# Attention in quarter tiles of the matmul array, placed between two down-projections, inside two fused MLPs

### What does this kernel compute?

```python
scores = scale * np.matmul(q_c, k_c.transpose(0, 1, 2, 4, 3))      # 64 x 64 per chunk and head
scores = scores - np.max(scores, axis=-1, keepdims=True)
attn = np.exp(scores)
attn = attn / (np.sum(attn, axis=-1, keepdims=True) + 1e-09)
out = np.matmul(attn, v_c)
x = np.ascontiguousarray(attn_out.transpose(0, 2, 1, 3)).reshape(B * S, H * D)
x = relu(x @ w_in)**2 @ w_out                                      # first MLP
x = g(x @ w_in_2) @ w_out_2        # g: h above 1, 0 below -1, (h+1)^2/4 between
```

### What was edited?

Six edits that go together:

- Head outputs and scores are computed in quarter tiles (64 rows by 64 columns of weights, 64 moving columns): 16 matmuls in place of 8 for each, none of them on zeros. The row half of the array decides the PSUM bank, so each of the two products lies over two banks, 256 columns in each.
- The banks of `s_ps`, `out_ps` and `h_ps` become one tensor `rest` of four banks. A visit at odd f writes the head outputs to `rest` 0 and 1 and the scores to 2 and 3 (at even f the other way round), and `rest` 1 and 2 are the two banks of `h_ps`. So heads wait for `hid_lo` of f-1 and scores for `hid_lo` of f.
- The visit moves: up(f), down(f-1), heads, scores, down(f), then up(f+1) (which now waits for `x_lo`), up(f+2) (which waits for `exped`), and down(f+1), whose matmuls are reordered so that those on the low part come last (`lo_last`). At the end of a tile this runs on into f = 0 and 1 of the next.
- ACT squares twice, once into `hid` high and once in PSUM, in place of square and cast; `hid_lo` also waits for the second.
- DVE's order: `turn_probs` and `find_max` come after the step's `hid_lo`; `copy_acc` at f = 0 comes ahead of the hidden chain on ACT and DVE in phase 0.
- PE's loop over tiles 2 to 5 is written out.

```diff
         acc = ps("acc", [P, KT, TILE])
-        h_ps = ps("h_ps", [P, 2, TILE])
-        s_ps = ps("scores_ps", [P, HP, P])
-        out_ps = ps("heads_out_ps", [P, HP, P])
+        rest = ps("heads_out_and_h_and_scores_ps", [P, 4, TILE])
+        h_ps = rest[:, 1:3, :]
+        out_ps = rest[:, 0, :].rearrange("p (hp n) -> p hp n", n=P)
+        s_ps = rest[:, 3, :].rearrange("p (hp n) -> p hp n", n=P)
...
+        def scores_at(f):
+
+            first = 0 if f % 2 == 0 else 2
+            return rest[:, first:first + 2, 0:TILE // 2].rearrange("p r (hp n) -> p r hp n", n=CHUNK)
+
+        def heads_out_at(f):
+
+            first = 2 if f % 2 == 0 else 0
+            return rest[:, first:first + 2, 0:TILE // 2].rearrange("p c (hp n) -> p c hp n", n=CHUNK)
...
-            def down(t, f, phase):
+            def down(t, f, phase, lo_last=False):
...
                 pe.wait_ge(hid_hi, s + 1)
-                pe.wait_ge(hid_lo, s + 1)
-                for j in range(KT):
-                    if f == 0 and past(t, 1):
+                if not lo_last:
+                    pe.wait_ge(hid_lo, s + 1)
+                both = ((HI, HI), (LO, HI), (HI, LO)) if phase == 0 else ((HI, HI), (HI, LO), (LO, HI))
+                for j, passes in ([(j, both[:2]) for j in range(KT)] + [(j, both[2:]) for j in range(KT)] if lo_last
+                                  else [(j, both) for j in range(KT)]):
+                    if f == 0 and past(t, 1) and both[0] in passes:
 
                         pe.wait_ge(acc_act if j % 2 == 0 else acc_dve, 2 * t - 1 + j // 2)
+                    if lo_last and j == 0 and both[2] in passes:
+                        pe.wait_ge(hid_lo, s + 1)
...
+            def heads_and_scores(t, f, g):
+
+
+                s, n = FT * t + f, GROUPS * (t + 1) + g
+                par = g % 2
+                pe.wait_ge(probs_turned, n + 1 - GROUPS)
+                pe.wait_ge(exped, n + 1)
+                pe.wait_ge(x_lo, n)
+                pe.wait_ge(hid_lo, s)
+                pe.wait_ge(v_loaded[par], V_DMAS * DMA * (n // 2 + 1))
+                heads = heads_out_at(f)
+                for hp in range(HP):
+                    for c in range(2):
+                        keys = slice(c * CHUNK, (c + 1) * CHUNK)
+                        for r in range(2):
+                            head = 2 * hp + r
+                            last = nc.tensor.matmul(heads[r * D:(r + 1) * D, c, hp, :], v_in[keys, par, head * D:(head + 1) * D],
+                                                    probs_diag[keys, head, keys], start=True, stop=True)
+                last.then_inc(headed, 1)
+                if ends(t, g + 1):
+                    return
+                pe.wait_ge(qk_turned, n + 2 - EARLY)
+                pe.wait_ge(hid_lo, s + 1)
+                scores = scores_at(f)
+                for hp in range(HP):
+                    for r in range(2):
+                        head_rows = slice(r * D, (r + 1) * D)
+                        for c in range(2):
+                            rows = slice(c * CHUNK, (c + 1) * CHUNK)
+                            last = nc.tensor.matmul(scores[rows, r, hp, :], qk_t[head_rows, hp, 0, rows],
+                                                    qk_t[head_rows, hp, 1 + r, rows], start=True, stop=True)
+                last.then_inc(scored, 1)
...
             def tile(t, par, phase, attends):
                 last = isinstance(t, int) and t == END - 1
+                after_visit = phase == 0 and past(t, 1)
+                visits = [f for f in range(FT) if attends and QUARTER - 1 in group_and_parts(t, f)[1]]
                 for f in range(FT):
+                    alone = f - 1 in visits or (f == 0 and after_visit)
+                    second = f - 2 in visits or (f == 1 and after_visit)
+                    done = GROUPS * (t + 1) + len([v for v in visits if v < f])
+                    if alone and f > 0:
+                        pe.wait_ge(x_lo, done)
+                    if second and done < NG:
+                        pe.wait_ge(exped, done + 1)
                     if (past(t, 1) or f >= 2) and not (last and f == FT - 1):
                         up(t, f, par, phase)
...
-                    g, parts = group_and_parts(t, f)
-                    if attends and QUARTER - 1 in parts:
-                        head_out(GROUPS * (t + 1) + g, g % 2)
-                        if not ends(t, g + 1):
-                            score(GROUPS * (t + 1) + g + 1)
-                    if f > 0:
-                        down(t, f - 1, phase)
+                    if alone:
+                        pass
+                    elif f > 0:
+                        down(t, f - 1, phase, lo_last=second)
                     elif past(t, 1):
                         before = 0 if isinstance(t, int) and t == TILES else phase
                         down(t - 1, FT - 1, before)
+                    if f in visits:
+                        heads_and_scores(t, f, group_and_parts(t, f)[0])
+                        down(t, f, phase)
...
-            tile(0, 0, 0, True)
-            tile(1, 1, 0, True)
-            with pe.Fori(2, LAST_A - 2, 2) as t:
-                tile(t, 0, 0, True)
-                tile(t + 1, 1, 0, True)
-            tile(LAST_A - 2, 0, 0, True)
-            tile(LAST_A - 1, 1, 0, True)
+            for t in range(LAST_A):
+                tile(t, t % 2, 0, True)
...
-            def exponentials(n, par):
+            def exponentials(n, par, f):
...
-                for head in range(H):
+                scores = scores_at(f)
+                for head in (*range(1 - f % 2, H, 2), *range(f % 2, H, 2)):
...
                         nc.scalar.activation(squares, squares, ACT.Relu).then_inc(relu_done, 1)
                         act.wait_ge(relu_done, s + 1)
+                        if past(s, 2):
+                            act.wait_ge(slice_used, s - 1)
+                        nc.scalar.activation(hid[:, half, HI, :], squares, ACT.Square).then_inc(hid_hi, 1)
                         nc.scalar.activation(squares, squares, ACT.Square).then_inc(raw_ready, 1)
...
-                    for r in (1, 2):
-                        if attends and r in parts:
-                            turn_probs(n, r - 1)
-                    if attends and 3 in parts and not ends(t, g + 1):
-                        find_max(n + 1, (g + 1) % 2)
...
                     dve.wait_ge(hid_hi, s + 1)
+                    if phase == 0:
+                        dve.wait_ge(raw_ready, s + 1)
...
+                    for r in (1, 2):
+                        if attends and r in parts:
+                            turn_probs(n, r - 1)
                     if attends and 3 in parts:
-                        x_in_lo(n, 1 - par, g)
+                        if not ends(t, g + 1):
+                            find_max(n + 1, (g + 1) % 2, f)
+                        heads_in_lo(n, 1 - par, g, f)
```

More of the change, by code:

```diff
@@ L174, in qk_of @@
             return qk_in[:, 0 if g in (0, 3) else 1, :, :]
+        def scores_at(f):
[4 more added lines that the diff above has]
+            return rest[:, first:first + 2, 0:TILE // 2].rearrange("p c (hp n) -> p c hp n", n=CHUNK)
         def out_ps_of(n):
-            return acc[:, 3, :].rearrange("p (hp n) -> p hp n", n=P) if spare(n) else out_ps[:]
+            return acc[:, 3, :].rearrange("p (hp n) -> p hp n", n=P) if spare(n) else out_ps
         block = ctx.enter_context(nc.Block())
@@ L449, in score @@
             def score(n):
[L450 to L457, removed]
+                pe.wait_ge(q_copied, n + 1)
+                pe.wait_ge(k_copied, n + 1)
+                if n > 0:
                     pe.wait_ge(shifted, n)
@@ L585, in exponentials @@
                 act.wait_ge(probs_turned, n - GROUPS)
-                for head in range(H):
+                scores = scores_at(f)
+                for head in (*range(1 - f % 2, H, 2), *range(f % 2, H, 2)):
                     pair, keys = head // 2, slice(head % 2 * CHUNK, (head % 2 + 1) * CHUNK)
-                    last = nc.scalar.activation(probs_of(n)[:, pair, keys], s_ps[:, pair, keys], ACT.Exp, scale=SCALE,
+                    last = nc.scalar.activation(probs_of(n)[:, pair, keys], scores[:, head % 2, pair, :], ACT.Exp, scale=SCALE,
                                                 bias=bias[:, par, head:head + 1], accum_out=total[:, par, head:head + 1])
@@ L618, in copy_turned, with copy_acc, heads_in_hi @@
                 last.then_inc(p_copied, 1)
+            def copy_acc(t):
+                if past(t, 2):
+                    act.wait_ge(stored, DMA * (t - 1))
+                for j in (0, 2):
+                    act.wait_ge(acc_done, (KT - 1) * (t - 1) + j + 1)
+                    nc.scalar.copy(stage[:, j, :], acc[:, j, :]).then_inc(acc_act, 1)
+            def heads_in_hi(n, half, g, f):
+                act.wait_ge(headed, n + 1)
```

(21 more changed lines are left out.)

49 lines of the change are left out of this document (20 added, 29 removed).

### What does the profiler show before the change?

The page is one execution under the profiler, slowest core; times in us unless marked ns, Lnnn a source line. Parts: engine busy times, 40 slices in busy tenths (PEclk is TensorE's granted clock), DMA queues, the critical chain, the costliest instruction groups (busy, mean ns, idle before and its releaser), DMA issues.

```text
span 1667.4 us, 22419 instructions
## 1 busy us (share of the span) xinstructions
PE 1659.9 (100%) x8346; PEld 1372.2 (82%) x8346; DVE 870.3 (52%) x1628; ACT 605.6 (36%) x1409; POOL 130.1 (8%) x138
## 2 busy tenths in 40 slices
PE   9999999999999999999999999999999999999999
PEld 8888888887888888888888888888888888888887
DVE  6776666665666676664123444444444444344433
ACT  5554444444434443443553222222222222222222
POOL 5640000000000000000571000000000000000000
PEclk9999999999999999999999999999999999999999
DMA  9522121111212121210331010101010101010000
GB/s 185 136 74 57 39 64 38 45 39 28 70 26 64 39 56 28 61 29 26 120 95 63 1 51 0 51 0 50 0 50 0 50 0 50 0 38 13 13 14 26
DMA packets 126646, 74.59 MB, mean 45 GB/s; under 512 B 115552, under 2 KB 115552, under 8 KB 124256
## 3 DMA queue, kind: packets, MB, share of 16 engines
q1 hardware_dynamic: 119328, 56.11, 12.7%
q0 software_dynamic: 5120, 16.78, 3.5%
q10 hardware_dynamic: 2112, 0.52, 0.2%
HBM read 54.53 MB, written 18.87 MB: 44 GB/s over the span
## 4 chain that ended last, share of the span: by engine, by line
PE 98%; DVE 1%; ACT 0%; issue 0%; POOL 0%; DVEq 0%; POOLq 0%
PE h_ps L381 46%; PE acc L414 24%; PE acc L418 23%; PE heads_out_ps L495 2%; PE scores_ps L462 2%; PE h_ps L392 0%; PE heads_out_ps L427 0%; PE acc L475 0%; DVE prob_sum L775 0%; DVE q_t_and_k_t_by_head L739 0%; DVE v_and_probs_diag L813 0%; PE heads_out_ps L524 0%; PE acc L446 0%; DVE score_max L760 0%; DVE q_t_and_k_t_by_head L748 0%
## 5 line engine op out<-in xcount | busy, mean ns | idle before, releaser
L381 PE MATMUL h_ps<-x_t_split,w_in_split 128*128 128x512 f32 x3432 | 824.3, 389 | 0.8 <-issue 0.8
L381 PEld LDWEIGHTS h_ps<-x_t_split,w_in_split 128*128 128x128 f32 x3432 | 644.1, 188 | 134.9 <-issue 1.2
L414 PE MATMUL acc<-hidden_split,w_out_split 128*128 128x512 f32 x1728 | 419.6, 392 | 0.4 <-DVE hidden_split L843 0.4
L418 PE MATMUL acc<-w_out_split,hidden_split 128*128 128x512 f32 x1728 | 414.7, 389 | 0.0
L414 PEld LDWEIGHTS acc<-hidden_split,w_out_split 128*128 128x128 f32 x1728 | 321.7, 188 | 72.2 <-issue 6.8
L418 PEld LDWEIGHTS acc<-w_out_split,hidden_split 128*128 128x128 f32 x1728 | 324.3, 188 | 67.4
L837 DVE SCALAR_TENSOR_TENSOR hidden_raw<-hidden_raw 128x512 f32<-128x512 f32 x144 | 99.7, 692 | 348.9 <-ACT hidden_raw L636 348.9
L630 ACT ACTIVATE h_ps<-h_ps 128x512 f32<-128x512 f32 x144 | 83.8, 582 | 435.8 <-PE h_ps L381 433.8
L739 DVE STREAM_TRANSPOSE q_t_and_k_t_by_head<-qk_in 32x256 f32<-32x256 f32 x496 | 215.9, 435 | 8.0
L636 ACT ACTIVATE hidden_raw<-h_ps 128x512 f32<-128x512 f32 x144 | 86.1, 598 | 364.8 <-PE h_ps L381 364.8
L843 DVE TENSOR_TENSOR hidden_split<-h_ps,hidden_split 128x512 fp32r<-128x512 f32 x144 | 99.5, 691 | 211.5 <-ACT hidden_split L641 211.2
(11 more groups left out here) (76 smaller groups left out, 521.8 us busy)
## 6 DMA issues: line engine op xcount, KB each, us to landing
v_and_probs_diag<-in_v_dram SPq DMA_DIRECT2D x72, 128.0 KB, 3.1
mlp_out_t<-stage SPq DMA_DIRECT2D x9, 1024.0 KB, 4.3
v_and_probs_diag<-mlp_out_t SPq DMA_DIRECT2D x9, 1024.0 KB, 7.0
qk_in<-in_q_dram SPq DMA_DIRECT2D x68, 128.0 KB, 3.1
qk_in<-in_k_dram SPq DMA_DIRECT2D x68, 128.0 KB, 3.1
out_dram<-stage SPq DMA_DIRECT2D x8, 1024.0 KB, 5.0
stage<-in_moe_w_in_dram POOLq DMA_DIRECT2D x16, 256.0 KB, 3.6
stage<-in_moe_w_out_dram POOLq DMA_DIRECT2D x16, 256.0 KB, 3.2
```

Source lines behind the costliest of these rows:

```text
L381: last = nc.tensor.matmul(h_ps[:, bank, :], w_in[:, kt, w, cols], x_t[:, par, x, kt, :], start=(kt == 0 and w == HI and x == HI), stop=(kt ...
L414: last = nc.tensor.matmul(acc[:, j, :], w_out[:, f, w, cols], hid[:, half, x, :], start=first, stop=end)
L418: last = nc.tensor.matmul(acc[:, j, :], hid[:, half, w, cols], w_out[:, f, x, :], start=first, stop=end)
```

### How long did it take before?

| what | value |
|---|---|
| time, median of 3 runs | 1669.8 us (1669.62 to 1669.84) |
| time of the profiled execution | 1669.97 us |
| its span, first to last instruction | 1667.4 us |
| PE busy | 1659.9 us, 100% |
| DVE / ACT / POOL busy | 870.3 / 605.6 / 130.1 us |

### Did it help?

Change in run time: -1.5%.

The changed kernel takes 1645.64 us (median of 4 runs, 1644.88 to 1645.76), the kernel before in the same session 1669.82. The ratio is 0.9853, 95% interval 0.9836 to 0.9870: 24.2 us faster. The prediction said 1644.6 us, 1640.5 to 1653.

What follows compares the result with a forecast made beforehand. PE was taken to bound the kernel, busy 1659.9 of 1667.4 us. Terms -25.4 - 0.4 - 1.05 - 0.6 + 2.1 = -25.3 us gave 1644.6 us, 8-in-10 range 1640.5 to 1653.

Steps and rivals of the forecast that it cites:

- Bound and visits: PE sets the time; each attention visit falls from 2.12 to 1.30 us, saving 0.82, 31 times 25.4 us.
- Rate of a set: Heads and scores: four quarter-tile matmuls run together, 0.058 us a set at 2.4 GHz, bounds 0.053 and 0.061.
- Rival B: Heads and scores: issue floor of 26.7 ns a record, a visit 2.08 us, time about 1669; 9%.
- Rival C: Heads and scores: row halves do not run together at full clock, 0.058 us a pair, visit 2.23, time 1674; 4%.
- Two clock levels: Warm-up: L524's quarter-tile stretch runs at 1.2 GHz by its pace, 0.107 us a set; full clock is 2.4 GHz.
- The new waits: PE at the new place: scores 0.6 us to spare, up(f+1) 1.0, up(f+2) covered, down(f+1) nothing lost with `lo_last`.
- rival A: Late DVE or ACT makes PE wait 0.3 us at each visit, 9 us lost, time 1654; 10%.
- Loop edge: PE's loop over tiles: up starts 0.95 us late and 0.1 slower at its edge; written out, saves 1.05 us.
- Tile 0's two waits: End of tile 0: down(14) 1.1 us late and scores 1.0 late for `hid_lo`, 2.1 us lost once, between 0 and 3.
- The old stall at 45 us: PE stall at 45.24 us, from `hid_lo` queued behind `turn_probs`; goes with DVE's new order, saving 0.6 us.
- The range: Whole kernel: forecast's own range 1640.5 (set's lower bound, no tile 0 loss) to 1647.5 us, forecast given 76%.
- the last visit: The last of 32 attention visits, head outputs only: saves 0.4 us.

Runs made afterwards that it cites:

- half_tiles_new_place: The changed kernel with heads and scores again as 128x64 half tiles, all other edits kept: 1669.96 us against 1669.95 for the kernel before.
- no_lo_last: The changed kernel, but the down-projection two steps behind a visit keeps its matmul order and waits for `hid_lo` before its first matmul: 1653.68 us.
- early_turns: The changed kernel with the probabilities' transposes (`turn_probs`) again ahead of the step's `hid_lo` on DVE: 1645.38 us.
- before_no_loop: The kernel before with only PE's loop over tiles 2 to 5 written out: 1668.79 us against 1669.95.
- tile0_order: The changed kernel with five q and k transposes moved ahead of `hid_lo`(13) on DVE in tile 0's step 13: 1643.48 us.
- row_half_last: The changed kernel with the loops of heads and scores turned, so the array's row half changes outermost: 1658.70 us, ratio 0.9935.
- tile0_order_x_first: tile0_order with one more edit, DVE taking `x_lo` of the heads ahead of the maximum: 1642.38 us, ratio 0.9839.

### Why was the prediction right?

- **Bound and visits.** Right: 0.80 us a visit for 0.82 forecast (exit and down 0.02 longer), 24.8 of the 25.4 us. half_tiles_new_place shows that the other edits bring none of the gain.
- **Rate of a set.** The step with most at stake, taken from L475 at the full clock and L524 at the lower: 0.058 forecast, 0.058 measured. Rival B (a floor of 26.7 ns a record) is refuted: a record costs 14.5 ns. Rival C is refuted too. The Trainium skill (TensorEngine Tiling (Array Packing), Instruction Overhead) gives each matmul some 60 cycles; taken for each record in turn, 25 ns as an estimate, this trace disagrees: 64 records take 1.09 us, not 1.6. As a least time of a set of four, which takes 58 ns, it is not tested. The prediction said that the rows before did not decide this. They did: at the 1.2 GHz that it gives L524's stretch, 60 cycles are 50 ns as an estimate, and a record there took 26.7.
- **Two clock levels.** The lower level of L524's stretch is read from PE's pace alone; the granted clock in the profile is 1.00 there too (0 to 6 us), in both kernels. The pace is clear: ten records of 128x128 take 2.50 us and later six take 0.83.
- **The new waits.** Margins forecast at scores, `x_lo` and down: 0.6, 1.0, 0 with `lo_last`; measured 0.63, 1.2 and 0.03 ahead of the due time. No wait in any group of later tiles, so rival A did not come. no_lo_last shows that `lo_last` is needed (7 us), early_turns that the later place of `turn_probs` is not.
- **Single terms.** Loop edge -1.05: gone, as before_no_loop shows, but worth 1.26 by the trace. Tile 0's two waits +2.1: 1.11 and 0.93, with slower starts 2.2, and tile0_order removes them. The old stall at 45 us is gone.
- **Missed, small.** In tile 0 `x_lo` comes late behind two visits, 0.66 us in all: I took the bias at its 0.17 us there too. The trace before already had it at 1.10 us in tile 0 (at 53.60 and at 101.36). And the warm-up ends 0.6 us later: four transposes at 5.89 take 1.11 us, the same four took 0.66 before, so by the pace PE reached the higher level later here, though it was busy from 1.54 us in both. This is no effect of the change: before_no_loop has 1.11 too, and tile0_order 0.66. In seven of the 13 profiled executions a DMA of k also comes 0.2 to 1.6 us late in the warm-up.
- **The range.** The lower end of the forecast's own range, 1640.5, is 0.5 too high for what it was said to add up: 27.9 + 0.4 + 1.65 off 1669.9 is 1640.0. Nothing hangs on it.

The span, stage by stage, from PE's starts in the two traces:

| stage | forecast, us | measured, us |
|---|---|---|
| 31 visits | -25.4 | -24.8 |
| the last visit | -0.4 | -0.4 |
| the loop's edge | -1.05 | -1.26 |
| the old stall | -0.6 | -0.6 |
| tile 0's two waits | +2.1 | +2.2 |
| late `x_lo` in tile 0 | none | +0.66 |
| warm-up | none | +0.6 |
| span | -25.3 | -23.6 |

So the forecast came nearer than its terms earned. The span fell 1.7 us less than forecast; 0.8 of it came back outside the span, where the kernel before had 2.6 us in this execution and the changed one 1.8. In other executions of the kernel before this part is mostly 1.8 as well. That much is luck.

### What carries over to other kernels?

When matmuls multiply padding zeros, cut them into as many array tiles as the data has blocks, and order them so that every run of four records goes to four tiles: the order alone was worth 13 us here. Price a new form of matmul from its nearest forms at the same clock level, and read from a warm-up what can run together. Moving work to another place costs nothing as long as each new wait lies under a block of its own. Check the waits whose margin is under the 0.15 us that PE took here from the end of what it waited for to its start (116.19 to 116.34), and the stretches where another engine slows small operations.

### What did the runs show of the hardware?

- Matmuls in 64x64 tiles started out of program order (row_half_last), up to six records past waiting ones. The Trainium skill (TensorE: Matmul & The Clock Gate, The mechanism) says that they start strictly in program order; this trace disagrees (a score at 591.97, heads after it at 592.02).
- A 128x8 operation of DVE took 1.58 us in place of 0.17 beside a 1.30 us operation of POOL. Near 80 us of eight runs it took from 0.80 to 1.69 us, depending on when it began, and always ended 0.04 us after POOL's (80.47 after 80.43 in the changed kernel, 79.62 after 79.58 in tile0_order_x_first), so it seems to wait for the end of POOL's.
- With the row half changing within each four records, 64x64 tiles of 64 moving columns took 58 ns for a set of four; with the row half last, a visit took 1.50 us in place of 1.09.
- PE's start behind a hardware loop's edge was 0.95 us late in phase 0 of the kernel before (1.26 us with the slower blocks behind it) and 1.3 us late once in phase 1 of no_lo_last, and on time at other edges. Why one edge and not another stays open.
